# Softmax and first taps of a later tile in the first layer's phase, one tap per step elsewhere, and weight splits in two steps of three

## The edit

Softmax operations and the first three tap multiplies (operations 0 to 8) of a tile move into the layer 1 phase ahead of the layer 2 phase that held them, at steps 5, 8, 10, 12 and 14; the exp of the softmax on ScalarE goes with them. The other eleven are placed one per step in the layer 2 phase, but for the last two. The attention of tile 1, in the very first phase, keeps all its operations there and is spread over twelve steps. The last round of the loop is written out, as it has no further tile. The weight splits move from one per step in steps 0 to 9 to two in three steps, and later ones to other steps; the last part of chunk 3 moves from step 7 to step 10, with chunk 3 first used at step 12.

```diff
--- before.py
+++ after.py
@@ -172,8 +172,8 @@
 
 
         first_late = 4 * (2 * chunks - 2)
-        cut_step = dict(zip(range(8, 8 * chunks), (0, 1, 2, 3, 4, 5, 6, 7, 8, 9, 11, 12, 14, 15, 17, 18,
-                                                   20, 21, 22, 23, 25, 26, 27, 28)))
+        cut_step = dict(zip(range(8, 8 * chunks), (0, 1, 3, 4, 6, 7, 9, 10, 12, 13, 14, 15, 17, 18, 19, 20,
+                                                   21, 22, 23, 24, 25, 26, 27, 28)))
 
         def cuts_at(step):
             return [n for n, at in cut_step.items() if at == step]
@@ -506,17 +506,17 @@
                     cut_weight(n)
                 if 4 <= f < 6:
                     copy_y(1, 1, f - 4)
+                if f == 6:
+                    soften(2)
                 if 9 <= f < 11:
                     round_y(0, 1, f - 9)
 
             phase(0, 0, during_first)
             phase(steps, 1, during_second)
-            with act.Fori(0, tiles - 2) as t:
+            def both_phases(t, ahead):
                 q0 = pair + t * pair
 
                 def during_l2(f):
-                    if f == 1:
-                        soften(t + 2)
                     if 4 <= f < 6:
                         copy_y(2 * t + 2, 0, f - 4)
                     if f == 12:
@@ -530,11 +530,17 @@
                         round_y(t + 1, 1, f - 2)
                     if 4 <= f < 6:
                         copy_z(2 * t + 3, 1, f - 4)
+                    if f == 6 and ahead:
+                        soften(t + 3)
                     if 8 <= f < 10:
                         copy_o(t, 1, f - 8)
 
                 phase(q0, None, during_l2)
                 phase(q0 + steps, t + 2, during_l1)
+
+            with act.Fori(0, tiles - 3) as t:
+                both_phases(t, True)
+            both_phases(tiles - 3, False)
 
             last_q = pair * (tiles - 1)
             phases = 2 * tiles
@@ -700,10 +706,19 @@
                     if side is not None:
                         side(f)
 
-            def ops_at(f):
-
-                return {0: (0, 1), 2: (2, 3, 4, 5), 3: (6, 7), 4: (8, 9), 5: (10,), 6: (11, 12), 7: (13,),
-                        8: (14, 15), 9: (16, 17), 10: (18, 19)}.get(f, ())
+            def ops_first(f):
+
+                return {0: (0, 1), 1: (2, 3, 4, 5), 2: (6,), 3: (7,), 4: (8, 9), 5: (10,), 6: (11,), 7: (12, 13),
+                        8: (14,), 9: (15,), 10: (16, 17), 11: (18, 19)}.get(f, ())
+
+            def ops_ahead(f):
+
+                return {5: (0, 1), 8: (2, 3, 4, 5), 10: (6,), 12: (7,), 14: (8,)}.get(f, ())
+
+            def ops_rest(f):
+
+                return {0: (9,), 1: (10,), 2: (11,), 3: (12,), 4: (13,), 5: (14,), 6: (15,), 8: (16,), 9: (17,),
+                        10: (18, 19)}.get(f, ())
 
 
             convolve(0, [n for n in range(ATT_OPS) if n not in (14, 16, 17)])
@@ -711,7 +726,7 @@
                 cut_x(0, 0, 1, part)
 
             def during_first(f):
-                convolve(1, ops_at(f))
+                convolve(1, ops_first(f))
                 if f == 13:
                     cut_x(1, 0, 0, 0)
                 if f == 14:
@@ -723,17 +738,18 @@
                     sum_y(0, 1)
                 if 10 <= f < 12:
                     cut_y(0, 1, f - 10)
+                convolve(2, ops_ahead(f))
                 for n in cuts_at(steps + f - 1):
                     if n >= first_late:
                         cut_weight(n)
 
             phase(0, 0, None, during_first)
             phase(steps, 0, 0, during_second)
-            with dve.Fori(0, tiles - 2) as t:
+            def both_phases(t, ahead):
                 q0 = pair + t * pair
 
                 def during_l2(f):
-                    convolve(t + 2, ops_at(f))
+                    convolve(t + 2, ops_rest(f))
                     if f == 7:
                         sum_y(t + 1, 0)
                     if f == 13:
@@ -747,9 +763,15 @@
                         cut_y(t + 1, 1, f - 3)
                     if f == 6:
                         sum_z(t, 1)
+                    if ahead:
+                        convolve(t + 3, ops_ahead(f))
 
                 phase(q0, 1, 0, during_l2)
                 phase(q0 + steps, 0, 1, during_l1)
+
+            with dve.Fori(0, tiles - 3) as t:
+                both_phases(t, True)
+            both_phases(tiles - 3, False)
 
             last_q = pair * (tiles - 1)
```

## The computation

```python
B, S, D = 2, 4096, 192;  H, K, group, d_ff = 8, 7, 24, 2048
w = weight_gen - np.max(weight_gen, axis=-1, keepdims=True)      # (B, S, H, K)
w = np.exp(w)
w = w / (np.sum(w, axis=-1, keepdims=True) + 1e-09)
x_pad = np.concatenate([np.zeros((B, K - 1, D)), x], axis=1)
x_unf = x_pad[:, np.arange(S)[:, None] + np.arange(K), :].reshape(B, S, K, H, group)
x = np.einsum('bshk,bskhg->bshg', w, x_unf).reshape(B * S, D)
h = x @ w_in                                                     # layer 1
y = np.where(h > 0.0, h, np.exp(np.minimum(h, 0.0)) - 1.0) @ w_out
h = y @ w_in2                                                    # layer 2
out = (h * np.clip(h + 3.0, 0.0, 6.0) / 6.0) @ w_out2
```

## Baseline

| what | value |
| --- | --- |
| median time of three runs | 1279.29 us |
| span of the profiled execution | 1277.0 us |
| busy: TensorE matmul, VectorE, ScalarE, GpSimd | 1225.4, 884.2, 714.0, 743.7 us |
| granted TensorE clock, steady part | 1.00 |
| first matmul of step 0 of the first phase begins at | 31.73 us |
| TensorE busy in 0 to 76 us, and in 76 to 152 us | 38.66 us, 75.34 us |
| first matmuls of two steps in a row, layer 2 phase, begin at | 201.68 and 204.00 us |
| VectorE clamp of h (layer 1), making of g (layer 1), of g (layer 2) | 692, 678, 679 ns each |
| ScalarE exp (layer 1), rounding to g_hi | 633, 629 ns each |
| GpSimd g_lo, mean | 1367 ns |
| VectorE tap multiply, tap add, mean | 1330, 1528 ns |
| VectorE softmax operations 2 to 5 of tile 2, begin to end | 197.49 to 199.40 us |
| the same four of tile 1, in the first phase | 38.73 to 41.69 us |

### One profiled run, no edit

One profiled execution on the slowest core, in us unless ns is written; L12 is line 12 of the kernel. 1 busy time (PEld: TensorE's weight loads), 2 busy tenths in 40 slices (PEclk: granted clock), 3 DMA queues, 4 the chain that ended last, 5 costly groups with the idle time before them and its releaser, 6 DMA issues.

```text
span 1277.0 us, 16553 instructions
## 1 busy us (share of the span) xinstructions
PE 1225.4 (96%) x5312; PEld 981.9 (77%) x5312; DVE 884.2 (69%) x1207; ACT 714.0 (56%) x1264; POOL 743.7 (58%) x546
## 2 busy tenths in 40 slices
PE   0899999999999999999999999999999999999998
PEld 0578787887878878787787878878787787878886
DVE  6858759576695866769577685866869577695442
ACT  2676565655555555565655655555564655656554
POOL 7786555555555555555555555555555555565554
PEclk9999999999999999999999999999999999999999
DMA  5230001000000000000000010000000000000000
GB/s 156 60 113 9 32 13 34 0 16 31 16 31 12 4 31 16 31 12 28 6 16 31 12 34 12 4 31 16 31 12 10 24 16 31 12 0 8 4 1 25
DMA packets 13870, 31.37 MB, mean 25 GB/s; under 512 B 1316, under 2 KB 7586, under 8 KB 13856
## 3 DMA queue, kind: packets, MB, share of 16 engines
q1 hardware_dynamic: 13856, 31.19, 7.5%
HBM read 24.89 MB, written 6.29 MB: 24 GB/s over the span
## 4 chain that ended last, share of the span: by engine, by line
POOL 46%; issue 36%; PE 14%; DVE 2%; POOLq 1%; DMA 1%; ACT 0%; SPq 0%; DVEq 0%
POOL g_lo L788 45%; PE acc_tail L315 1%; PE h L292 1%; PE h L299 1%; PE acc_main L317 1%; PE acc_main L316 1%; PE h L293 1%; PE h L296 1%; PE h L300 1%; PE acc_main L309 1%; PE acc_tail L310 1%; POOLq L787 1%; DVE tap L624 1%; DVE conv L604 1%; DMA x_tile<-in_x 1%
## 5 line engine op out<-in xcount | busy, mean ns | idle before, releaser
L788 POOL TENSOR_TENSOR g_lo<-g_full,g_hi 128x512 fp32r<-128x512 f32 x511 | 698.1, 1367 | 518.9 <-ACT g_hi L422 518.8
L422 ACT ACTIVATE g_hi<-g_full 128x512 fp32r<-128x512 f32 x512 | 322.2, 629 | 129.9 <-DVE g_full L644 119.6
L631 DVE TENSOR_SCALAR pre<-h 128x512 f32<-128x512 f32 x240 | 166.0, 692 | 256.7 <-PE h L300 256.6
L408 ACT ACTIVATE pre<-pre 128x512 f32<-128x512 f32 x240 | 151.9, 633 | 235.2 <-DVE pre L631 234.9
L411 ACT ACTIVATE pre<-h 128x512 f32<-128x512 f32 x256 | 152.0, 594 | 152.8 <-PE h L300 152.5
L644 DVE SCALAR_TENSOR_TENSOR g_full<-pre,h 128x512 f32<-128x512 f32 x256 | 172.8, 679 | 88.0 <-ACT pre L411 88.0
L315 PE MATMUL acc_tail<-g_lo,out_tail 128*128 128x512 f32 x512 | 206.3, 403 | 16.4 <-POOL g_lo L788 14.7
L292 PE MATMUL h<-feed_hi,in_lo 128*128 128x512 f32 x512 | 205.1, 401 | 0.8 <-ACT feed_hi L433 0.8
L299 PE MATMUL h<-feed_tail,in_tail_hi 128*128 128x512 f32 x512 | 202.9, 396 | 0.0
L293 PE MATMUL h<-feed_hi,in_hi 128*128 128x512 f32 x512 | 202.7, 396 | 0.0
L309 PE MATMUL acc_main<-g_hi,out_lo 128*128 128x512 f32 x512 | 202.4, 395 | 0.0
(11 more groups left out here) (69 smaller groups left out, 1097.4 us busy)
## 6 DMA issues: line engine op xcount, KB each, us to landing
x_tile<-in_x SPq DMA_DIRECT2D x14, 960.0 KB
result<-o_tile SPq DMA_DIRECT2D x16, 384.0 KB, 2.3
stage_out<-in_moe_w_out SPq DMA_DIRECT2D x8, 384.0 KB, 4.4
stage_in<-in_moe_w_in SPq DMA_DIRECT2D x8, 256.0 KB, 3.2
stage_tail<-in_moe_w_in SPq DMA_DIRECT2D x16, 128.0 KB, 3.7
gen<-in_weight_gen SPq DMA_DIRECT2D x16, 112.0 KB, 2.0
x_tile<-in_x SPq DMA_DIRECT2D x1, 768.0 KB
x_tile<-in_x SPq DMA_DIRECT2D x2, 283.5 KB
```

Source lines behind the costliest of these rows:

```text
L422: nc.scalar.activation(g_hi[:, f % RING, :], g_full[:, f % RING, :], ACT.Copy).then_inc(hi_ready, 1)
L788: nc.gpsimd.tensor_tensor(g_lo[:, slot, :], g_full[:, slot, :], g_hi[:, slot, :].bitcast(F32), ALU.subtract).then_inc(lo_ready, 1)
```

## Forecast, written ahead of the run

The prediction took TensorE to bound the kernel, at 2.32 us a step. From 1279.3 us it took 5.5 us for the steady part and 1 us for the start, giving 1272.8 us, range 1267 to 1281.

## Timing with the edit

Run time went down by 0.64%.

The kernel after takes 1271.21 us, the median of four runs (1269.94 to 1273.74), against 1279.43 us for the kernel before (four runs, 1278.55 to 1280.51). The ratio is 0.9936, with a 95% interval of 0.9924 to 0.9949: 8.2 us, or 0.6%, faster. The forecast of 1272.8 us is 1.6 us from it. As will be seen, the terms behind that forecast were wrong in both directions. The profiled execution of the kernel after was the fastest of its four, and the two spans differ by 8.9 us where the medians differ by 8.2.

The account below looks back on a forecast made before the run.

Parts of the forecast that it names:

- The idle time comes where VectorE has two taps in one step: Layer 2 phases: TensorE idles 0.68 us of 38 where taps pair up; one tap a step should leave it full.
- At most 14 x 0.68 = 9.5 us: Layer 2 phases: largest gain from removing TensorE's 0.68 us of idle time in each of fourteen phases.
- New idle time at 0.3 us a phase in layer 1: Layer 1 phases: moved attention work was to cost TensorE 0.3 us a phase, 4 us in all.
- VectorE 1.0 to 2.0 us behind: Layer 1, step 8: four softmax operations cause this delay; taps of steps 10, 12 and 14 keep part.
- The 1.7 us that g_lo was said to have to spare: Layer 1 phases: estimated slack of g_lo, some 1.7 us, where g is made after the next step's clamp.
- Two splits in three steps relieve it; 1 us of gain at the start: Start: TensorE lost some 6 us waiting for g_lo; fewer splits per step relieve it, counted as 1 us gain.
- The wait at step 12: First phase: chunk 3's last part ready after 5.5 us, wanted after 3.5; a new wait of about 2 us.
- VectorE is also fuller in the second phase: Second phase at the start: VectorE has more work; no separate size, within the 1 us gain counted there.
- 5.5 us from the loop: Steady part: gain of about 5.5 us, from at most 9.5 us won and 4 us of new idle time.
- The way to the slower side: Layer 1: TensorE waits 1 us a phase, 14 against 9.5 won, start gives nothing: 1284 us; slower given 0.15.

## Looking back

### Why the total was right and its terms were not

A phase is one layer of one tile, in 16 steps. In each step VectorE makes a value g, GpSimd makes its low part g_lo, and TensorE uses both three steps later; attention operations are side work in VectorE's stream.

**The main cause of the gain.** In the kernel before, the attention operations in steps 0 to 10 of each layer 2 phase put VectorE into arrears: it was busy 18.98 of 19.01 us in steps 4 to 11, g was begun 6.0 us after the last matmul of its h in step 9 (1.06 us where VectorE is free), and TensorE lost 0.4 us in step 10 and 0.8 us in step 12 waiting for g_lo. Moving nine of twenty attention operations to the layer 1 phase brought g to at most 1.4 us behind (1.8 in the first round) and the phase from 39.07 to 37.86 us. Over fourteen pairs of phases that is 16.8 us, the first of them only 1.0 us shorter. Shown from both sides: with all twenty kept in the phase but spread over its steps the kernel took 1280.6 us, no gain; with nine moved and the rest left in late pairs it took 1270.8 us, with layer 2 phases of 37.9 us, nearly all of the gain. Whether all twenty would fit if the taps began earlier, in steps 0 to 3 where VectorE had 1.5 us free, was not run.

**"The idle time comes where VectorE has two taps in one step."** Wrong as a cause. I read one pair beside a slow add and one late g, and took that place for the reason. A pair does make g later, but with the pairs of steps 6, 8, 9 and 10 kept and nine operations moved away the phase lost nothing: what counts is all that has piled up by then. What I could have read is g against its h, step by step: 2.2 us late in step 3, 4.6 in step 6, 6.0 in step 9, with VectorE at 9.27 of 9.30 and 9.71 of 9.71 us in steps 4 to 11.

**"At most 14 x 0.68 = 9.5 us."** Mis-sized: it was 1.2 us a phase, 16.8 in all. The 0.68 us were a window's length less TensorE's busy time. But a matmul's record lasts 0.40 us while the next starts after 0.23, so each pause hides 0.17 us: the pause of 0.30 us in step 10 left 0.13 us of idle time, and that of 0.72 us in step 12 left 0.55. The first matmul behind each pause cost 0.11 us more. From one step's first matmul to the next's the loss is whole: steps of 2.73 and 3.71 us against 2.32 and 2.90.

**"New idle time at 0.3 us a phase in layer 1."** Wrong: zero. The layer 1 phases took 37.86 us before and 37.87 after, though VectorE went from 22.3 to 28.4 us of work in one. The softmax group and three taps stand two or more steps apart, and the free steps between let VectorE catch up: g began 1.1 us later than usual in step 8, behind the softmax group, was back to its usual 3.4 us in step 9, and was 0.5 us late in step 10. I had put VectorE 1.0 to 2.0 us behind and the taps to keep part of that. The 1.7 us that g_lo was said to have to spare was worked out from no row; the trace shows only that 1.1 us did not use it up. These two errors add up to 11 us of gain that I did not count.

**"Two splits in three steps relieve it; 1 us of gain at the start."** Wrong in sign: the first two phases lost 8.3 us, 4.4 of them in the first. The wait at step 12 for the last part of chunk 3 was foreseen, but at 2 us; it was 4.0. I had the part ready 5.5 us after the first product of step 10 and TensorE wanting it after 3.5; the trace has 9.8 and 5.8. The 5.5 us left out that GpSimd was behind already: it had no free moment from 54 us to 70 us, and earlier g_lo and splits in that stretch took up to 2.0 us each. And I left out what a wait does to TensorE's clock: the granted clock fell to 0.50 for the following 4 us, and that step took 4.99 us where it had taken 3.26. The relief itself was real: TensorE's waits for g_lo in the first phase fell from 7.0 us (I had said some 6) to 4.8 us with the new order of splits alone, but 4.7 us of waits for weight parts came in their place. Spreading tile 1's attention over the first phase has a part in the loss too: with that and the same spreading in the layer 2 phases as the only change, steps 0 to 12 took 0.9 us longer. With the new order of splits alone the kernel took 1284.6 us, 4.6 us over before; with the attention change alone it took 1268.5 us, 2.7 us under the kernel after. With the last two parts one step earlier the wait was still 2.8 us and the time 1271.0 us, no measurable gain.

**"VectorE is also fuller in the second phase."** Right, and given no size of its own; that phase took 3.85 us longer. There VectorE has the last eight weight splits and the parts of y as well as tile 2's softmax and taps. With tile 2's attention kept out of that phase it fell from 41.0 to 37.3 us, and the kernel took 1268.8 us.

**The sum.** I forecast 5.5 us from the loop and 1 us from the start, 6.5 in all. The trace has +16.8 and -8.3, with 0.3 us from an earlier first step: 8.9 us of span, 8.2 us timed. That the forecast time was near is luck: a gain undercounted by 11 us met losses undercounted by 9 us. The way to the slower side, that layer 1 would come to wait 1 us a phase, had no part in it; the losses were all in the first two phases. None of what was lost belongs to the gain: the old split order alone, and tile 2's attention kept whole in the layer 2 phase alone, each gave some of it back. The two together were not run.

### What to carry to other kernels

Before you reorder side work on a busy engine, follow how late its main output is, step by step, and compare that with when the consumer needs it. Where the engine is full all through a stretch, spreading the work within the stretch wins nothing; being full is harmless if it enters the stretch without arrears (9.33 of 9.33 us busy, and no loss), so what counts is work moved out of the stretch or from ahead of it. Measure a pipelined engine's losses from the start of one step to the start of the next, since its busy time hides every short pause. Look at a steady-state change's first and last rounds as a case of their own, because the phase that takes the moved work there may already be carrying something that the loop does not; and when side work feeds a consumer with a deadline, count its place in the producer's queue and not the step that it is named for.

### What the hardware showed that I had not expected

A wait of 4.0 us on TensorE cost more than itself: the granted clock was 0.73 in the 4 us of the wait, 0.50 in the next four and 0.91 in the four after, with matmuls 0.43 us apart at the low level. The step behind took 4.99 us, and 4.58 us behind a wait of 2.8 us; without such a wait, in the kernel with the attention change alone, the same step took 3.71 us. Behind the wait of 2.8 us the first matmuls still started 0.23 us apart, at full clock, and the low level came 0.9 us after the wait had ended (granted clock 0.50 from 71.4 to 74.4 us).

Operations of two SBUF inputs on VectorE and GpSimd stretch one another. In the loop of the kernel before, g_lo took 1.29 us where no tap ran beside it and up to 2.16 us beside one; the tap add took 0.95 us where it had all but ended when g_lo began (212.45 against 213.28 us), and up to 2.05 us beside g_lo. The Trainium skill, "SBUF — State Buffer", section "SBUF: two separate sides", says that the two engines hold a shared pair of ports as an exclusive lock for a whole instruction, also where VectorE reads both its inputs from SBUF; the durations agree in kind, though the trace shows the stretch and not the ports. So where the taps stand against g_lo sets their price: the tap multiply's mean went from 1330 to 1572 ns with the change, and in the loop TensorE did not feel it.
